# Serving the experts in the order in which routing rounds close them, each next round inside the turn before

## What was changed

The eight experts are no longer served in the order 0 to 7 after all routing is done, but in the order in which rounds fill them. Only round 0 is done before the experts begin. Round n runs inside turn n-1, and says in time which expert is next.

- A round now searches seven digits (the logit's bits); equal logits are resolved by counting them in token order (`take_tied`). It is cut into functions: `round_begin`, `compare`, `enough`, `settle`, `take_above`, `take_tied`. Then `pick_expert` names a full expert that is not yet served, and `number_members`, `spread_members` and `write_list` make the list of its 272 token numbers with one more small matmul (`members_before`) and 17 with 68 columns of weights (`list_members`).
- PE runs the round's matmuls between its own products. `between(unit)` is called before every third matmul; unit 0 is the first of h2, unit 24 the first of x2, unit 56 the first of `into(0)`, unit 72 the end of `into(1)`.
- DVE's code has the pieces of the round written out between the low parts of the turn. `round_begin` of the round after the next stands at the end of the turn, with `compare` of digit 0 behind h1.
- The token rows lie in DRAM (`x_rows`): SP stores each pair's `o_sb` there during attention (a 256 KB transfer per pair; POOL's copy to `x_sb` is gone). The 17 scatters and the load of sorted rows are gone; POOL gathers the next expert's 272 rows with four indirect transfers (`gather`).
- POOL splits `w_in` during attention, as soon as it is loaded; SP then loads `w_out` into `stage` right behind attention. POOL's splitting of the first expert's weights is gone; DVE does it at the start of the experts.
- SP reads the picked expert's number from SBUF (`picked`) before it loads weights. `w2` lies in slots 0, 1, 2, 4; its first quarter is now split inside the turn too (8 half quarters there instead of 6), and `w1`'s split in the steps k has 8 pieces instead of 10 with `w2`'s. Slot 4 shares its place with `xrow` and `orow`, so the last quarter waits for the output's scatters (`s_sent`).

```diff
     q_l, k_l, v_l, q_g, k_g, v_g = (a.rearrange("b h s d -> (b h) s d") for a in (q_l, k_l, v_l, q_g, k_g, v_g))
-    xg_dram = nc.dram_tensor("x_global", (P, DM), F32, kind="Internal").ap()
-    xp_dram = nc.dram_tensor("x_by_expert", (N, XW), F32, kind="Internal").ap()
...
+                sp.wait_ge(s_o, n + 1)
+                sp.sem_inc(s_sp, 1)
+                sp.dma_start(x_dram[bass.ds(S * (n // HP) + SG, SL), bass.ds(P * (n % HP), P)]
+                             .rearrange("(i p) d -> p i d", p=P), o_sb[par][:, :, :]).then_inc(s_xst[par], 16)
...
-        def attention_pool(pool):
-            def body(n, m, par, last):
-                pool.wait_ge(s_o, n + 1)
-                pool.sem_inc(s_pool, 1)
-                nc.gpsimd.tensor_copy(x_sb[:, bass.ds(NI * (n // HP), NI), bass.ds(P * (n % HP), P)],
-                                      o_sb[par][:, :, :]).then_inc(s_xcopy, 1)
...
+        def compare(dve, n, j):
+            do, until, link, at_step = round_dve(dve, n, BEGIN + 3 * j)
+            k = KS[j]
+            for t0, t1 in ((0, HALF), (HALF, NT + 1)):
+                nc.vector.tensor_tensor(ge[:, 0:k, t0:t1], y[:, t0:t1].unsqueeze(1).to_broadcast([P, k, t1 - t0]),
+                                        kval[:, 0:k, t0:t1], ALU.is_ge).then_inc(s_ge, 1)
+            if j < ND - 1:
+                link(nc.vector.tensor_tensor(z[:, :], y[:, 0:NT], digit[:, j + 1, :], ALU.add))
+
+        def enough(dve, n, j):
+            dve.wait_ge(s_cnt, n * ND + (j + 1))
+            nc.vector.tensor_scalar(sat[:, 0:KS[j]], pO[0:E, 0:KS[j]], need8[:, :], None, ALU.is_ge).then_inc(s_sat, 1)
+
+        def settle(dve, n, j):
+            do, until, link, at_step = round_dve(dve, n, BEGIN + 3 * j + (1 if j < ND - 1 else 0))
+            k = KS[j]
+            dve.wait_ge(s_any, n * ND + (j + 1))
+            link(nc.vector.tensor_scalar(anyk[:, 0:k], pX[:, 0:k], 0.5, None, ALU.is_gt, ALU.add, accum_out=found[:, :]))
+            if j < ND - 1:
+                link(nc.vector.tensor_scalar(y[:, 0:NT], z[:, :], found[:, :], RADIX, ALU.subtract, ALU.mult))
+            else:
+                link(nc.vector.tensor_scalar(z[:, :], y[:, 0:NT], found[:, :], None, ALU.subtract))
+                at_step(BEGIN + SEARCH)
+
+        above = won[:, 0, :, 1:NT + 1].rearrange("p e t -> p t e")
+        tied = won[:, 1, :, 1:NT + 1].rearrange("p e t -> p t e")
+
...
+        def take_above(dve, n):
+            do, until, link, at_step = round_dve(dve, n, BEGIN + SEARCH)
+            past = z[:, :].unsqueeze(2).to_broadcast([P, NT, E])
+            do(nc.vector.scalar_tensor_tensor(above, past, 0.5, choice[:, :, :], ALU.is_gt, ALU.mult))
+            link(nc.vector.scalar_tensor_tensor(tied, past, 0.0, choice[:, :, :], ALU.is_equal, ALU.mult))
+            with nc.allow_low_precision("counts up to NT"):
+                nc.vector.tensor_reduce(out=wonsum[:, :, :], in_=won[:, :, :, 1:NT + 1], axis=AX, op=ALU.add)\
+                    .then_inc(s_took, 1)
+            do(nc.vector.tensor_tensor(owner[:, :, :], owner[:, :, :], above, ALU.add))
+            at_step(BEGIN + SEARCH + 3)
...
+        def spread_members(dve, n):
+            do, until, link, at_step = round_dve(dve, n, BEGIN + SEARCH + FINISH + 8)
+            dve.wait_ge(s_base, n + 1)
+            link(nc.vector.tensor_tensor(rank[:, :], run[:, :], pT[0][:, 32:33].to_broadcast([P, NT]), ALU.add))
+            link(nc.vector.tensor_tensor(rank[:, :], rank[:, :], member[:, :], ALU.mult))
+            link(nc.vector.tensor_tensor(passed[:, :, :], rank[:, :].unsqueeze(2).to_broadcast([P, NT, NSUB]),
+                                         group[:, :].unsqueeze(1).to_broadcast([P, NT, NSUB]), ALU.is_ge))
+            link(nc.vector.tensor_reduce(out=groups[:, :], in_=passed[:, :, 1:NSUB], axis=AX, op=ALU.add))
+            link(nc.vector.scalar_tensor_tensor(row[:, :], groups[:, :], -float(SUB), rank[:, :], ALU.mult, ALU.add))
+            do(nc.vector.tensor_tensor(part[:, :, :, :], passed[:, :, :].unsqueeze(3).to_broadcast([P, NT, NSUB, 2]),
+                                       ids[:, :, :].unsqueeze(2).to_broadcast([P, NT, NSUB, 2]), ALU.mult))
+            nc.vector.tensor_tensor(hot[:, :, :], row[:, :].unsqueeze(2).to_broadcast([P, NT, SUB]),
+                                    row_of[:, :].unsqueeze(1).to_broadcast([P, NT, SUB]), ALU.is_equal).then_inc(s_hot, 1)
+            at_step(BEGIN + SEARCH + FINISH + 14)
+
...
+        def write_list(dve, n, numbered):
+            do, until, link, at_step = round_dve(dve, n, BEGIN + SEARCH + FINISH + 14)
+            dve.wait_ge(s_listed, n + 1)
+            link(nc.vector.tensor_copy(pair_id[:, :, :], pT[1][0:SUB, 0:2 * NSUB].rearrange("p (s b) -> p s b", b=2)))
+            link(nc.vector.scalar_tensor_tensor(whole[:, 0:NSUB], pair_id[:, :, 0], 16.0, pair_id[:, :, 1], ALU.mult, ALU.add))
+            if numbered is not None:
+                dve.wait_ge(s_number, numbered)
+            nc.vector.tensor_tensor(number_next[:, :], whole[:, 0:NSUB], whole[:, 1:NSUB + 1], ALU.subtract)\
+                .then_inc(s_list, 1)
...
+        def count_choices(pe, n, j):
+            k = KS[j]
             for t in range(NT):
-                nc.gpsimd.indirect_dma_start(xp_dram, bass.IndirectOffsetOnAxis(slot[:, t:t + 1].bitcast(U32), 0),
-                                             x_sb[:, t, :], None).then_inc(s_scatter, 16)
+                if t == 0 or t == HALF:
+                    pe.wait_ge(s_ge, n * (2 * ND) + (2 * j + (1 if t == 0 else 2)))
+                last = nc.tensor.matmul(pO[0:E, 0:k], choice[:, t, :], ge[:, 0:k, t], start=t == 0, stop=t == NT - 1)
+            last.then_inc(s_cnt, 1)
+
+        def any_enough(pe, n, j):
+            pe.wait_ge(s_sat, n * ND + (j + 1))
+            nc.tensor.matmul(pX[:, 0:KS[j]], ones[0:E, :], sat[:, 0:KS[j]], start=True, stop=True).then_inc(s_any, 1)
+
...
+        def list_members(pe, n):
+            pe.wait_ge(s_hot, n + 1)
+            for t in range(NT):
+                last = nc.tensor.matmul(pT[1][0:SUB, 0:2 * NSUB], hot[:, t, :], part[:, t, :, :].rearrange("p s b -> p (s b)"),
+                                        start=t == 0, stop=t == NT - 1)
+            last.then_inc(s_listed, 1)
...
+        def split_pool_win(pool):
+            pool.wait_ge(s_hi, 16)
+            split_parts(win_hi, win_lo)
+
+        def split_pool_wout(pool):
             pool.wait_ge(s_lgdone, 1)
-            pool.wait_ge(s_xg, 16)
+            pool.wait_ge(s_xst[0], 16 * (PAIRS // 2) + 1)
+            pool.wait_ge(s_xst[1], 16 * (PAIRS // 2) + 1)
             pool.dma_start(wout_hi[:, :, :], w_out.rearrange("(c p) f -> p c f", p=P)).then_inc(s_hi, 16)
-            for k, (hi, lo) in enumerate(((win_hi, win_lo), (wout_hi, wout_lo))):
-                pool.wait_ge(s_stage, 16 * (k + 1))
-                pool.wait_ge(s_hi, 16 * (k + 1) if k else 32)
-                h = hi[:, :, :].rearrange("p c f -> p (c f)")
...
+        PIECES = 8
+        PIECES_AT = {2: (0,), 3: (1,), 4: (2,), 5: (3,), 6: (4, 5), 7: (6, 7)}
+        W2_SLOT = (0, 1, 2, 4)
+        W2_AT = {4: (0,), 6: (1,), 7: (2, 3)}
...
+        COUNT_AT = {6 * j + 2: j for j in range(ND)}
+        ANY_AT = {6 * j + 4: j for j in range(ND)}
+        SUM_AT, BEFORE_AT, LIST_AT = 46, 63, 72
...
+
+                def between(unit):
+                    if not more:
+                        return
+                    if unit in COUNT_AT:
+                        count_choices(pe, e + 1, COUNT_AT[unit])
+                    if unit in ANY_AT:
+                        any_enough(pe, e + 1, ANY_AT[unit])
+                    if unit == SUM_AT:
+                        sum_taken(pe, e + 1)
+                    if unit == BEFORE_AT:
+                        members_before(pe, e + 1)
+                    if unit == LIST_AT:
+                        list_members(pe, e + 1)
+
                 for j in range(HEAD, JF):
+                    if j % 2 == 0:
+                        pe.wait_ge(s_wlo, e * PIECES + (j + 2))
                     emptied(pe, e, more, "h", j)
...
+                        if more:
+                            pe.wait_ge(s_list, e + 2)
                     if k >= 2:
                         outof(k - 2)
                 if more:
...
+                    r = e + 1
+                    enough(dve, r, 0)
+                    settle(dve, r, 0)
+                    compare(dve, r, 1)
+                    h_low(2)
+                    enough(dve, r, 1)
+                    settle(dve, r, 1)
+                    compare(dve, r, 2)
+                    h_low(3)
+                    enough(dve, r, 2)
+                    settle(dve, r, 2)
+                    compare(dve, r, 3)
+                    h_low(4)
+                    w2_low(0)
+                    enough(dve, r, 3)
+                    settle(dve, r, 3)
+                    compare(dve, r, 4)
+                    h_low(5)
+                    h_low(6)
```

(39 more changed lines are left out.)

720 lines of the change are left out of this document (382 added, 338 removed).

## The computation

```python
# 1. attention: 4 batches x 8 heads, 512 local + 32 global tokens, window of 32
# 2. a layer with 8 experts, each with room for N // 8 = 272 tokens
logits = x @ w_gate                        # 2176 x 8
order = np.argsort(-logits.flatten())
for idx in order:                          # best (token, expert) pair first
    tok, e = idx // E, idx % E
    if assigned[tok] >= 0 or counts[e] >= cap: continue
    assigned[tok] = e; counts[e] += 1
for e in range(E):
    mask = assigned == e
    out[mask] = np.maximum(x[mask] @ w1[e], 0.0) @ w2[e]     # 512 -> 1024 -> 512
# 3. a layer that is the same for every token
h = x @ w_in                               # 512 -> 2048
P = a[0] + a[1]*h + a[2]*h*h + a[3]*h*h*h
Q = 1.0 + abs(b[0])*abs(h) + abs(b[1])*h*h
out = (P / (Q + 1e-6)) @ w_out             # 2048 -> 512
```

## Baseline

| | us |
|---|---|
| median of 3 runs (1220.72 to 1223.32) | 1221.31 |
| the profiled execution | 1221.35 |
| its span in the trace | 1219.5 |
| PE busy, share of the span | 945.3, 78% |
| DVE busy | 771.3, 63% |
| ACT busy | 504.3, 41% |
| POOL busy | 125.2, 10% |

### One profiled run, no edit

How to read it: one execution, slowest core, us unless ns; L and a number is a source line. 1 busy time by engine, 2 the same in 40 slices (tenths; PEclk the granted TensorE clock), 3 DMA queues, 4 the chain that set the end, 5 groups by cost and what they waited for, 6 DMA issues and landing times.

```text
span 1219.5 us, 22493 instructions
## 1 busy us (share of the span) xinstructions
PE 945.3 (78%) x7705; PEld 878.5 (72%) x7705; DVE 771.3 (63%) x2019; ACT 504.3 (41%) x1108; POOL 125.2 (10%) x129
## 2 busy tenths in 40 slices
PE   5999999972234444309999999999999999999994
PEld 4877777852123333209899998998999989989994
DVE  4555555538876666503874966948849759488483
ACT  3555555520010000003754745737547457375461
POOL 2000000005540000040001010010010100100101
PEclk9999999975555555559999999999999999999998
DMA  7622222204320000044006024042060240420100
GB/s 221 205 66 66 66 66 66 47 10 139 138 69 0 0 0 0 18 169 138 21 18 158 0 70 105 0 118 56 17 158 0 67 108 0 119 56 14 57 1 18
DMA packets 106280, 80.61 MB, mean 66 GB/s; under 512 B 72016, under 2 KB 88400, under 8 KB 105232
## 3 DMA queue, kind: packets, MB, share of 16 engines
q1 hardware_dynamic: 97184, 62.83, 19.6%
q0 software_dynamic: 9072, 17.47, 4.6%
HBM read 70.94 MB, written 9.31 MB: 66 GB/s over the span
## 4 chain that ended last, share of the span: by engine, by line
PE 60%; DVE 21%; issue 9%; ACT 5%; POOL 2%; DMA 2%; DVEq 0%; ACTq 0%; SPq 0%; POOLq 0%
PE pS L1097 9%; PE pS L1099 9%; PE pS L1098 9%; PE pO L864 5%; PE pS L337 4%; DVE ge L807 3%; PE pO L360 3%; PE pO L361 2%; DVE den L1343 2%; PE pT L1097 2%; PE pT L1098 2%; PE pT L1099 2%; DVE g_lo L1334 1%; DVE y L823 1%; PE pT L420 1%
## 5 line engine op out<-in xcount | busy, mean ns | idle before, releaser
L1025 ACT ACTIVATE w_hi<-w_raw 128x512 fp32r<-128x512 f32 x80 | 48.2, 618 | 274.8 <-DMA w_raw<-in_moe_w 274.8
L864 PE MATMUL pO<-ge,choice 128*8 128x32 bf16 (+1 forms) x1071 | 71.3, 233 | 105.5 <-DVE ge L807 105.5
L1097 PE MATMUL pS<-x_hi,win_hi 128*128 128x272 f32 x512 | 149.3, 292 | 4.5 <-DVE num L1347 4.5
L1099 PE MATMUL pS<-x_hi,win_lo 128*128 128x272 f32 x512 | 148.0, 289 | 0.0
L1098 PE MATMUL pS<-x_lo,win_hi 128*128 128x272 f32 x512 | 147.9, 289 | 0.0
L864 PEld LDWEIGHTS pO<-ge,choice 128*8 128x8 bf16 x1071 | 59.1, 102 | 112.6 <-DVE ge L807 112.6
L1097 PEld LDWEIGHTS pS<-x_hi,win_hi 128*128 128x128 f32 x512 | 96.3, 188 | 6.6 <-DVE num L1347 6.3
L1098 PEld LDWEIGHTS pS<-x_lo,win_hi 128*128 128x128 f32 x512 | 96.4, 188 | 0.0
L1099 PEld LDWEIGHTS pS<-x_hi,win_lo 128*128 128x128 f32 x512 | 96.3, 188 | 0.0
L1097 PE MATMUL pT<-g_hi,wout_hi 128*128 128x272 f32 x256 | 76.0, 297 | 25.6 <-DVE g_lo L1334 25.6
L1402 POOL DMA_INDIRECT out<-orow,number x32 | 37.6, 1176 | 478.0 <-DVE orow L1384 470.7
(11 more groups left out here) (222 smaller groups left out, 2750.8 us busy)
## 6 DMA issues: line engine op xcount, KB each, us to landing
w_raw<-in_moe_w SPq DMA_DIRECT2D x64, 512.0 KB, 10.5
xrow<-x_by_expert SPq DMA_DIRECT2D x8, 561.0 KB
qn<-in_q_l SPq DMA_DIRECT2D x32, 128.0 KB, 2.4
kn<-in_k_l SPq DMA_DIRECT2D x32, 128.0 KB, 2.5
vn<-in_v_l SPq DMA_DIRECT2D x16, 256.0 KB, 2.8
stage<-in_moe_w_in SPq DMA_DIRECT2D x1, 4096.0 KB, 13.2
win_hi<-in_moe_w_in POOLq DMA_DIRECT2D x1, 4096.0 KB, 13.8
wout_hi<-in_moe_w_out POOLq DMA_DIRECT2D x1, 4096.0 KB, 16.1
```

The costliest lines, as they stand in the source:

```text
L864: last = nc.tensor.matmul(pO[0:E, 0:k], choice[:, t, :], ge[:, 0:k, t], start=t == 0, stop=t == NT - 1)
L1025: nc.scalar.activation(piece(w_hi, slot, k % 2), piece(w_raw, slot, k % 2), ACT.Copy).then_inc(s_whi, 1)
L1097: nc.tensor.matmul(dst, hi, x_hi, start=start, stop=False)
L1099: return nc.tensor.matmul(dst, lo, x_hi, start=False, stop=stop)
```

## Forecast, written ahead of the run

Routing bound by PE and DVE waiting for each other, expert turns by PE. Span 1219.5 - 208.5 (experts begin sooner) + 5 (first turn) + 91 (seven turns at 13) = 1107.0; plus 1.85 outside it, 1109 us, range 1070 to 1160.

## Timing with the edit

The kernel now needs 7.7% less time.

The changed kernel took 1128.32 us, the median of 4 runs (1124.15 to 1130.17), against 1222.21 us (1220.72 to 1223.32) for the kernel before beside it: a ratio of 0.9228, 95% interval 0.9197 to 0.9258. The forecast was 1109, its range 1070 to 1160. The profiled execution took 1130.17, its span is 1127.3, so 92.2 us have gone from the span. I compare spans here, because the steps of the prediction are stretches of it.

The account below looks back on a forecast made before the run.

Parts of the forecast that it names:

- signs of being wrong: Attention grows by more than 18 us, turns under 88 or over 103 apart, or the clock falls in the hidden part.
- Attention: POOL's w_in split during attention holds DVE at colliding instructions: 0 to 18 us for four subtractions, half taken, 9.
- First turn: First expert turn: 5 us added (ends 0 and 10) for DVE's weight splits and round 1's beginning; a round adds 13.
- Small matmuls: The round's own matmuls on PE in each turn displace products and count in full: 4 to 9 us, 6.5 taken.
- Digit 0: Start of a turn: a stall of 1.4 us for sat behind DVE's orow work, 0.6 gained ahead of orow.
- h7: At unit 30, x2's fourth bank waits for h7 behind digit 4's answer on DVE: a stall of 2.3 us.
- The seam: From the sum at unit 46 to into(2): starts 15.0 behind the sum, before 10.6; 3.4 us besides small matmuls.
- the rival that the clock falls: PE's waits in the round's part drop it to 1.2 GHz: 58 us a full turn, 461 for eight; chance 0.04.
- a transfer is late: Rival: w2's last quarter waits for the scatters, 2.6 us longer a turn, 1127; within the likeliest case's 0.62.
- 82 of 95 us: DVE's busy time in a turn with a round, 58.9 + 23, near its own bound, so a cheap turn is unlikely.
- crossings wait: Rival: both engines are in order, so late answers delay low parts and products; 21 us a turn, 1165; chance 0.20.
- The round hides: Rival: PE runs ahead less, so seam and h7 cost little; 6 us a turn, 1060; chance 0.14.

Follow-up runs that it names:

- e6: Changed kernel with POOL's split of w_in moved back behind attention, as in the kernel before: 1150.15 us, ratio 0.9387.
- e1: Changed kernel with h7's low part made before DVE answers digit 4, and some w2 splits and h5's low part moved: 1100.13 us, ratio 0.8996.
- e4: Changed kernel with 16 matmuls whose result nobody reads ahead of TensorE's wait for h7, DVE's order unchanged: 1115.00 us, ratio 0.9125.
- e3: Changed kernel with ge and its constants laid out tile by tile, so counting matmuls read neighbouring columns: 1111.42 us, ratio 0.9082.
- e9: Counting matmuls of digits 1 and 2 run twice in rounds 1 to 7, on the changed kernel with h7, seam and last w2 quarter earlier: 1105.56 us.
- e5: Changed kernel with the counting matmuls of all digits run twice in rounds 1 to 7: 1215.06 us, ratio 0.9921.
- e2: Changed kernel with members before multiplied at unit 60, not 63, and the wait for the list's number two units later: 1129.50 us, ratio 0.9229.
- e10: Changed kernel with h7, seam and last w2 quarter earlier, ge tile by tile, and low parts spread more evenly: 1070.14 us, ratio 0.8727.

## Review

### Why the prediction was right, and where it was not

The direction and its cause held: the experts begin 214.6 us sooner, and seven rounds inside the turns give more than half of it back. The time was 19 us over the forecast, inside its likeliest case (1085 to 1138). That it is no further off is in part luck: a turn was 4.6 us dearer than forecast because two terms were too small by 8.1 (small matmuls, clock) and the others too large by 3.5, and the start and the end of the kernel gave 9 back. Of the signs of being wrong that I had named, one came: the clock fell in the hidden part. The other two did not (attention grew by 4.3, turns are 97.0 to 99.5 apart). Term by term:

- **Attention.** The step "I take half, 9" was too high for this run: 2.5 us (e6), for `rowinv` alone met a subtraction at full price. The mechanism, one DVE instruction of POOL's length for a collision, held (4.62, and 3.92 to 4.66 in routing), but not the number of collisions. The other kernels with the same attention lost 0.9 to 8.3. With that, and `w_out` ready to be split at 297.3 in place of 306, the list came at 323.8, not 332.5, and the gather took 10.5 in place of 7.8, as POOL took 1.2 to begin and the landing had 3.9. In all 6.1 us less than forecast.
- **First turn** (from TensorE's start to the first `orow`). Forecast 13 + 5, measured 110.2 - 88.3 = 21.9. It has an h7 fall too, at 367, and is 5.2 shorter in e1 and 2.6 in e4; the rest was not taken apart.
- **Small matmuls: the term that failed.** "4 to 9 us; I take 6.5": 12.2 in e1, above the upper end. The matmuls themselves are 7.3, and of my two cases "the same if the strided reads of `ge` do" was the right one (e3, e9). With strided reads the matmuls alone are inside the 4 to 9. But the term counted matmuls only. Each of the 17 changes between products and small matmuls costs 0.29 besides, 4.9 a turn, and that had no term.
- **Digit 0.** 1.4 - 0.6 forecast. `sat` came with TensorE hardly waiting, and the wait for `orow` shrank from 1.2 to 0.5: -0.6, so 1.4 less than forecast.
- **h7.** 2.3 forecast, 1.96 measured, at the place and from the releaser named. e1 takes it away.
- **The seam.** 3.4 forecast. The waits are 1.4 for `number_next` and 0.5 for `x_lo`, against 0.6 before: 1.3. `into(2)` starts 13.4 behind the sum (575.34 to 588.71), where I had 15.0.
- **The clock.** "PEclk at 1.00 from the first turn on" was wrong, and the rival that the clock falls was judged by the stage's busy share. The share was even higher than the 80% that I named: 21.85 us of 24.57 ahead of the fall. It did not protect the clock. The fall behind h7 needed the wait of 2 us (e4), but e5 fell without one. It cost 2.4 us a turn; the fall at the seam cost nothing, since `g_lo` gave it back (e4, e2). The rival's price was far off all the same: 7 to 10 us of a turn were at half clock, and TensorE was busy 4 us longer for it (92.9 against 89.0 in e1), where the rival had 58 for a whole turn.
- **Steps k, transfers, last turn.** -0.65, nothing and nothing were forecast; in a clean turn `g_lo` has 3.1 against 3.2, no wait of TensorE, DVE or ACT for a transfer is in the turn, and the last turn is 77.4 against 77.2. So the rival "a transfer is late" met the time (1127) without its mechanism.
- **DVE's load.** "82 of 95 us" was too high: DVE is busy 76.9 of 99.4, 18 more than before and not 23. A cheaper turn was possible, as e10's 90.1 shows.
- **The end.** No term was forecast. The tail behind the last `orow` is 3.1 shorter (11.7 against 14.8), unexplained: the scatters are issued alike, and land sooner.

The sum of a typical turn: 12.2 small matmuls with their changes, 0.6 other waits, 2.4 the h7 wait (1.96) with what hangs on it, 2.4 the half clock behind it: 17.6. The forecast's 13 was 6.5 + 0.8 (digit 0) + 2.9 (digits 1 to 6, h7 among them) + 3.4 - 0.65, and nothing for the clock. Over the spans: the front 6.1 less than forecast, the first turn 3.9 more, the six intervals behind it 25.4 more (103.4 against 78), the end 3.1 less. That makes the 20 us between 1107.0 and 1127.3.

The rival "crossings wait" has 21 a turn, and 17.6 is nearer to that than to the forecast's 13. But its mechanism carried little: waits grew by 1.5 a turn. Only the h7 wait is of its kind (DVE stands 0.8 for the `any` of digit 4 before it comes to h7's low part), and that had a term of its own. "The round hides" had 6 a turn; even e10 has 90.1 - 81.8 = 8.3.

### What to carry to other kernels

Price small instructions that are put between large ones by their own rows plus the change-over on both sides, and ask of each operand whether it is read with a stride. A wait inside a busy stage can cost itself and the clock behind it; here that was 2.4 us where TensorE was the bound, and nothing where DVE bounded the stretch that followed. So ask what bounds that stretch before you count on the time of a removed wait. A busy stage is no proof of full clock: with twice the small matmuls the clock fell at 99% busy. Work moved onto a free engine (POOL during attention) let the experts begin 19.6 us sooner, with 2.5 lost in attention already paid; what it costs the neighbour differs from kernel to kernel (0.9 to 8.3), since it hangs on where the instructions meet.

### What the runs showed of the hardware that was not expected

- A matmul with 8 weight columns and 32 moving bf16 columns starts 59 ns behind the one before when the columns are 36 bytes apart, and 25 ns when they are neighbours; the first is the same at both clock levels (17 in 1.18 us).
- A wait of 1.96 us in a stretch in which TensorE was busy for 89% was followed by half clock, in six of seven turns; filled with matmuls whose result nobody reads, it was not. A wait of 1.95 in the seventh and one of 2.2 in e3 were not followed by it.
- In e5 the clock fell to half with TensorE busy 16.35 of the 16.50 us before, in runs of 34 small matmuls between products.
- The same split of `w_in` by POOL in the same attention code cost 0.9 to 8.3 us in different kernels; a DVE instruction of 0.16 us (`rowinv`) took 4.1 to 6.9 beside it.
- A change from fp32r products to one or more bf16 matmuls of another shape and back costs 0.3 us beside the matmuls (e1's rows: 0.31 for an `any`, 0.30 for a count).
- 119 matmuls more in the looped code of TensorE brought 9 instruction transfers a turn, where there had been none, and 2.5 us more idle at the turn's start; 34 or 16 more did not. The trace put that idle time down to a semaphore that was not its cause.
